# Masks of the local attention added by VectorE instead of TensorE, and the fifth product of a layer 2 step ahead of its second

### Which function is being tuned?

```python
def _attn_ref(q, k, v):                       # q, k, v: [2, 8, 576, 64]
    B, H, S, D = q.shape
    factor = 4
    scale = 1.0 / np.sqrt(D)
    def sm_attn(qq, kk, vv):
        s = scale * np.matmul(qq, kk.transpose(0, 1, 3, 2))
        s = s - np.max(s, axis=-1, keepdims=True)
        a = np.exp(s)
        a = a / (np.sum(a, axis=-1, keepdims=True) + 1e-09)
        return np.matmul(a, vv)
    # q_d, k_d, v_d: means over 4 neighbouring positions (144 of them)
    out_up = np.repeat(sm_attn(q_d, k_d, v_d), factor, axis=2)
    pos = np.arange(S)
    mask = np.abs(pos[:, None] - pos[None, :]) < factor
    scores = scale * np.matmul(q, k.transpose(0, 1, 3, 2))
    scores = np.where(mask, scores, -1000000000.0)
    ...
    return out_up + np.matmul(attn, v)

def _moe_ref(x, w_in, w_out):                 # x [1152, 512], w_in [512, 2048], w_out [2048, 512]
    h = x @ w_in
    g = np.where(h > 0.0, h, np.exp(np.minimum(h, 0.0)) - 1.0)
    return g @ w_out

def _moe2_ref(x, domain_probs, w1, w2):       # w1 [4, 512, 1024], w2 [4, 1024, 512]
    p = domain_probs / (domain_probs.sum(-1, keepdims=True) + 1e-09)
    for e in range(4):
        h = np.maximum(x @ w1[e], 0.0)
        out += p[:, e:e + 1] * (h @ w2[e])
```

### Which lines change?

Three things change. In the mixed blocks the zeros product and the mask products go; each local score starts its own columns, the waits for the pair's inputs move ahead of the last part of group 3, and VectorE adds a float32 mask to the local scores in PSUM before it takes their maximum. The masks are seven 64-column tiles that GpSimd copies from the band at the start. For pair 3 and the mixed pairs ScalarE, not VectorE, multiplies the pooled maximum by its scale, and in the mixed blocks the pooled reciprocals are taken in group 4's place instead of group 5's. In every step of layer 2 the fifth product and its sum come ahead of the second product and its low part.

```diff
--- before.py
+++ after.py
@@ -197,6 +197,7 @@
         o_pooled = sb1("o_pooled", [128, POOLED])
         x_sum = sb1("x_sum", [128, SEQ])
         band = sb1("band", [128, BAND_PAD + QT + WIN], BF16)
+        masks = sb1("masks", [128, SPANS[2][1] - SPANS[2][0] + 1, WIN])
         ident = sb1("ident", [128, 128])
         ident2 = sb1("ident2", [128, 128], BF16)
         zeros = sb1("zeros", [128, 512], BF16)
@@ -310,6 +312,18 @@
         def pooled_scale(u):
 
             return (HD ** -0.5 if isinstance(u, int) and u == 0 else 1.0) / FACTOR ** 2
+
+        def scaled_by_act(u):
+
+            return not isinstance(u, int) or u >= HALF_PAIRS - 1
+
+        def pooled_maxima(u, mode):
+
+            return u + 1 if mode == ALONE else 2 * u + 2 - HALF_PAIRS
+
+        def maxima(u, j):
+
+            return 2 * u + HALF_PAIRS - 1 + j if scaled_by_act(u) else 3 * u + j + 1
 
         def attnT_p_copies(u, mode):
 
@@ -455,14 +469,15 @@
                                          ident2[rows, rows], band_of(h, e0, e1), start=(n == 0), stop=False,
                                          skip_group_check=True)
 
-            def local_score(u, j, s, bank):
+            def local_score(u, j, s, bank, alone_in_cols=False):
 
                 at = WIN * (s - SPANS[j][0])
                 for h in range(2):
                     rows = slice(HD * h, HD * (h + 1))
                     last = nc.tensor.matmul(psum[part_of(h, j), bank, at:at + WIN],
                                             qT[slot(u)][rows, Q_AT[s]:Q_AT[s] + QT], kT[slot(u)][rows, WIN_AT[s]:WIN_AT[s] + WIN],
-                                            start=False, stop=(s == SPANS[j][1] - 1), skip_group_check=True)
+                                            start=alone_in_cols, stop=(alone_in_cols or s == SPANS[j][1] - 1),
+                                            skip_group_check=True)
                 if s == SPANS[j][1] - 1:
                     last.then_inc(scored, 1)
 
@@ -505,19 +520,13 @@
             def mixed_scores(u):
 
                 banks = [score_bank(u, j, MIXED) for j in range(3)]
-                pe.wait_ge(qTs_ready, u + 1)
-                pe.wait_ge(kTs_ready, u + 1)
-                nc.tensor.matmul(psum[:, banks[0], 0:64], zeros[:, 0:128], zeros[:, 0:64], start=True, stop=True)
                 for t in range(NPQ):
                     pooled_score(u, t)
                 first, second = range(*SPANS[1]), range(*SPANS[2])
-                band_masks(2, banks[2])
-                local_score(u, 2, second[0], banks[2])
-                band_masks(1, banks[1])
-                for n in range(1, len(second)):
-                    if n <= len(first):
-                        local_score(u, 1, first[n - 1], banks[1])
-                    local_score(u, 2, second[n], banks[2])
+                for n in range(len(second)):
+                    local_score(u, 2, second[n], banks[2], True)
+                    if n < len(first):
+                        local_score(u, 1, first[n], banks[1], True)
 
             def turn_attn(u, j, mode):
 
@@ -568,9 +577,11 @@
                                                 start=True, stop=True)
                 last.then_inc(mixed, 1)
 
-            def product(bank_cols, w_hi, w_lo, x_hi_, x_lo_, chunks, done):
+            def product(bank_cols, w_hi, w_lo, x_hi_, x_lo_, chunks, done, pair=None):
 
                 for n in range(chunks):
+                    if pair is not None and n == chunks - 1:
+                        scores_ready(pair)
                     nc.tensor.matmul(bank_cols, w_hi(n), x_hi_(n), start=(n == 0), stop=False)
                     nc.tensor.matmul(bank_cols, w_hi(n), x_lo_(n), start=False, stop=False)
                     last = nc.tensor.matmul(bank_cols, w_lo(n), x_hi_(n), start=False, stop=(n == chunks - 1))
@@ -585,7 +596,13 @@
                 else:
                     pe.wait_ge(y_added, Y_CREDIT + T1 * KC * w + g - 11)
 
-            def group1(w, b, g):
+            def scores_ready(u):
+
+                pe.wait_ge(out_free, 2 * u + OUT_CREDIT)
+                pe.wait_ge(qTs_ready, u + 1)
+                pe.wait_ge(kTs_ready, u + 1)
+
+            def group1(w, b, g, pair=None):
 
                 bank = MOE_BANKS[g % 4]
                 if g == 0:
@@ -595,7 +612,7 @@
                     bank_free1(w, g)
                     product(psum[:, bank, 0:N1],
                             lambda k: wa_hi[:, k, 128 * f:128 * (f + 1)], lambda k: wa_lo[:, k, 128 * f:128 * (f + 1)],
-                            lambda k: x_hi[:, k, t0:t0 + N1], lambda k: x_lo[:, k, t0:t0 + N1], KC, group_done)
+                            lambda k: x_hi[:, k, t0:t0 + N1], lambda k: x_lo[:, k, t0:t0 + N1], KC, group_done, pair)
                     return
                 tt, c = divmod(g - UP1, KC)
                 t0 = b * SEQ + N1 * tt
@@ -627,11 +644,12 @@
 
                 for g in range(GROUPS1):
                     if not isinstance(i, int) or g >= OPEN[0]:
-                        group1(i, 0, g)
+                        group1(i, 0, g, u if g == 3 else None)
+                    elif g == 3:
+                        scores_ready(u)
                     if g == 0 and not isinstance(i, int):
                         turn_in(u)
                     elif g == 3:
-                        pe.wait_ge(out_free, 2 * u + OUT_CREDIT)
                         mixed_scores(u)
                     elif g in (8, 10, 11):
                         turn_attn(u, (8, 10, 11).index(g), MIXED)
@@ -779,16 +797,17 @@
                     pe.wait_ge(y_added, YS_LAYER1 - 3 + p)
                     bank_free(3, p)
                     product2(bank(BANK_B, p), weight_sum(S2, p), token_sum(T2_), True, False, p6_done)
-                pe.wait_ge(y_lo_ready, Y_PARTS * b + 6)
-                pe.wait_ge(wa_lo_ready, KC * (w + 1))
-                for p in range(PAIRS2):
-                    pe.wait_ge(p1_copied, PAIRS2 * (v + BLOCKS7) + p + 1)
-                    product2(bank(BANK_A, p), weights(0, 1, p), tokens(1, 0), False, True, p2_done)
+                pe.wait_ge(y_lo_ready, Y_PARTS * b + 4)
                 pe.wait_ge(s_lo_ready, 3 * (j + BLOCKS7) + 2)
                 for p in range(PAIRS2):
                     pe.wait_ge(y_added, YS_LAYER1 - 1 + p)
                     bank_free(2, p)
                     product2(bank(BANK_C, p), weight_sum(S1, p), token_sum(T1_), True, False, p5_done)
+                pe.wait_ge(y_lo_ready, Y_PARTS * b + 6)
+                pe.wait_ge(wa_lo_ready, KC * (w + 1))
+                for p in range(PAIRS2):
+                    pe.wait_ge(p1_copied, PAIRS2 * (v + BLOCKS7) + p + 1)
+                    product2(bank(BANK_A, p), weights(0, 1, p), tokens(1, 0), False, True, p2_done)
                 for p in range(PAIRS2):
                     pe.wait_ge(u2_ready, PAIRS2 * (v + BLOCKS7) + p + 1)
                     product2(bank(BANK_B, p), weights(1, 0, p), tokens(0, 1), False, False, p7_done)
@@ -916,7 +935,13 @@
 
             def exponentiate(u, j, mode):
 
-                act.wait_ge(max_ready, 3 * u + j + 1)
+                if j == 0 and scaled_by_act(u):
+                    act.wait_ge(max_p_ready, pooled_maxima(u, mode))
+                    nc.scalar.activation(neg_max[:, STATS[0]], neg_max[:, STATS[0]], ACT.Copy, scale=pooled_scale(u)
+                                         ).then_inc(max_scaled, 1)
+                    act.wait_ge(max_scaled, u + 2 - HALF_PAIRS)
+                else:
+                    act.wait_ge(max_ready, maxima(u, j))
                 if mode == ALONE and u > 0:
                     act.wait_ge(attn_turned, 3 * (u - 1) + j + 1)
                 out, width, scale = (attn_p, POOLED, pooled_scale(u)) if j == 0 else (attn, WIN, 1.0)
@@ -1265,11 +1290,18 @@
                 else:
                     runs = ((STATS[j].start, score_bank(u, j, mode), STATS[j].stop - STATS[j].start),)
                 width = WIN if j else POOLED
+                if j and mode == MIXED:
+
+                    at, bank, n = runs[0]
+                    scores = psum[:, bank, 0:n * width]
+                    nc.vector.tensor_tensor(scores, scores, masks[:, j - 1:j - 1 + n, :].rearrange("p c k -> p (c k)"), ALU.add
+                                            ).then_inc(masked, 1)
+                    dve.wait_ge(masked, 2 * u + j - 2 * HALF_PAIRS)
                 for at, bank, n in runs:
                     nc.vector.tensor_reduce(neg_max[:, at:at + n], psum[:, bank, 0:n * width].rearrange("p (t k) -> p t k", t=n),
                                             X, ALU.max, negate=True).then_inc(max_ready if j else max_p_ready, 1)
-                if j == 0:
-                    dve.wait_ge(max_p_ready, u + 1 if mode == ALONE else 2 * u + 2 - HALF_PAIRS)
+                if j == 0 and not scaled_by_act(u):
+                    dve.wait_ge(max_p_ready, pooled_maxima(u, mode))
```

(32 more changed lines are left out.)

### What does the profiler show before the change?

How to read it: one execution, slowest core, us unless ns; L and a number is a source line. 1 busy time by engine, 2 the same in 40 slices (tenths; PEclk the granted TensorE clock), 3 DMA queues, 4 the chain that set the end, 5 groups by cost and what they waited for, 6 DMA issues and landing times.

```text
span 635.9 us, 13151 instructions
## 1 busy us (share of the span) xinstructions
PE 627.0 (99%) x4788; PEld 582.6 (92%) x4788; DVE 350.3 (55%) x787; ACT 284.2 (45%) x787; POOL 323.1 (51%) x278
## 2 busy tenths in 40 slices
PE   8999999999999999999999999999999999999998
PEld 5789999999999999989899899899899889989987
DVE  5966556464669767854365265255365355355352
ACT  5887565665768677543152152152142142242210
POOL 3785544444587999988065065064164163160200
PEclk9999999999999999999999999999999999999999
DMA  9873515151221322211011011022011021010012
GB/s 187 190 225 89 145 68 148 60 130 64 96 83 67 132 66 66 67 68 67 1 66 67 2 66 66 0 66 66 0 66 66 0 69 63 0 67 2 0 51 100
DMA packets 51636, 46.11 MB, mean 73 GB/s; under 512 B 31632, under 2 KB 34192, under 8 KB 51600
## 3 DMA queue, kind: packets, MB, share of 16 engines
q1 hardware_dynamic: 50416, 45.34, 24.2%
q10 hardware_dynamic: 1184, 0.30, 0.2%
HBM read 43.27 MB, written 2.36 MB: 72 GB/s over the span
## 4 chain that ended last, share of the span: by engine, by line
PE 94%; DVE 2%; POOL 2%; ACT 1%; issue 0%; DVEq 0%
PE psum L574 17%; PE psum L576 16%; PE psum L575 16%; PE psum L644 10%; PE psum L648 10%; PE psum L646 10%; PE psum L717 2%; PE psum L715 2%; PE psum L716 2%; POOL x_lo L1708 1%; PE psum L566 1%; PE psum L559 1%; PE psum L423 1%; PE psum L430 1%; PE psum L463 1%; PE psum L532 1%
## 5 line engine op out<-in xcount | busy, mean ns | idle before, releaser
L1692 POOL TENSOR_TENSOR wb_lo<-wb_raw,wb_hi 128x512 fp32r<-128x512 f32 x64 | 82.0, 1295 | 183.4 <-ACT wb_hi L959 183.4
L1500 DVE SCALAR_TENSOR_TENSOR o_acc<-psum,gate_now,o_acc 128x512 f32<-128x512 f32 (+1 forms) x73 | 54.2, 743 | 125.7 <-PE psum L576 125.4
L576 PE MATMUL psum<-wb_hi,h_lo 128*128 128x512 f32 (+1 forms) x292 | 113.0, 387 | 0.0
L575 PE MATMUL psum<-wb_lo,h_hi 128*128 128x512 f32 (+1 forms) x292 | 113.0, 387 | 0.0
L574 PE MATMUL psum<-wb_hi,h_hi 128*128 128x512 f32 (+1 forms) x292 | 112.7, 386 | 0.0
L1069 ACT ACTIVATE h_hi<-psum 128x320 fp32r<-128x320 f32 (+1 forms) x128 | 52.4, 412 | 87.5 <-DVE psum L1471 39.5
L1692 POOL TENSOR_TENSOR wa_lo<-wa_raw,wa_hi 128x512 fp32r<-128x512 f32 x60 | 77.5, 1315 | 16.5 <-ACT wa_hi L1000 16.5
L1075 ACT COPY sums<-psum 128x256 f32<-128x256 f32 (+1 forms) x32 | 12.8, 400 | 153.7 <-PE psum L648 153.7
L644 PE MATMUL psum<-x_hi,wa_hi 128*128 128x256 f32 (+2 forms) x228 | 67.3, 295 | 0.8 <-POOL x_lo L1708 0.8
L648 PE MATMUL psum<-x_hi,wa_lo 128*128 128x256 f32 (+2 forms) x228 | 67.4, 296 | 0.0
L646 PE MATMUL psum<-x_lo,wa_hi 128*128 128x256 f32 (+2 forms) x228 | 67.3, 295 | 0.0
(11 more groups left out here) (201 smaller groups left out, 1664.9 us busy)
## 6 DMA issues: line engine op xcount, KB each, us to landing
wa_raw<-in_moe_w_in SPq DMA_DIRECT2D x8, 1024.0 KB, 5.2
wb_raw<-in_moe_w_out SPq DMA_DIRECT2D x8, 1024.0 KB, 5.1
wa_raw<-in_moe_w SPq DMA_DIRECT2D x8, 1024.0 KB, 4.9
wb_raw<-in_moe_w SPq DMA_DIRECT2D x8, 1024.0 KB, 5.1
out<-o_acc SPq DMA_DIRECT2D x8, 256.0 KB, 2.0
v_win<-in_v SPq DMA_DIRECT2D x20, 80.0 KB, 3.6
q_in<-in_q SPq DMA_DIRECT2D x10, 144.0 KB, 4.3
v_in<-in_v SPq DMA_DIRECT2D x5, 288.0 KB
```

The costliest lines, as they stand in the source:

```text
L575: nc.tensor.matmul(bank_cols, w_hi(n), x_lo_(n), start=False, stop=False)
L576: last = nc.tensor.matmul(bank_cols, w_lo(n), x_hi_(n), start=False, stop=(n == chunks - 1))
L1500: nc.vector.scalar_tensor_tensor(o_acc[:, m, cols], psum[:, DOWN2_BANKS[(MT * half + m + n) % 2], cols], gate_now[:, m:m + 1], o_acc[:, m, ...
L1692: nc.gpsimd.tensor_tensor(lo[:, c, :], raw[:, c, :], hi[:, c, :].bitcast(F32), ALU.subtract).then_inc(lo_ready, 1)
```

### How long did it take before?

| what | value |
| --- | --- |
| time, median of 3 runs | 637.81 us (637.73 to 638.41) |
| profiled execution | 637.67 us, span 635.9 us, granted clock 1.00 |
| TensorE (PE) busy | 627.0 us, 99% of the span |
| VectorE (DVE) busy | 350.3 us, 55% |
| ScalarE (ACT) busy | 284.2 us, 45% |
| GpSimd (POOL) busy | 323.1 us, 51% |
| chain that ended last | PE 94%, DVE 2%, POOL 2%, ACT 1% |
| row maxima of a mixed pair, third block | 0.41 us over 256 columns, 0.55 us over 384 |
| GpSimd before its first sum, which starts at 9.75 us | 6.83 us idle, until a load lands |

### What did the forecast say?

The prediction took TensorE, busy for 99% of the span, to bound the kernel. It summed 1.2 + 0.45 + 0.78 = 2.4 us off 637.81 us, giving 635.4 us, with 634.4 to 636.8 us as the range.

### Did it help?

The edit hardly moved the run time (-0.18%).

The changed kernel takes 636.89 us (median of 22 runs, 635.95 to 640.45); the kernel before, run beside it, takes 638.34 us (median of 22, 637.73 to 642.02). The ratio is 0.9982 with a 95% interval of 0.9973 to 0.9990: 1.15 us less, between 0.64 and 1.72. The prediction said 2.4 us less, a ratio of 0.9962. The medians are 1.45 us apart; three executions of the changed kernel, 638.49, 639.82 and 640.45 us, pull its mean up, and their mean granted clock was 0.997, 0.997 and 0.995 where the other nineteen had 0.999 or 1.00. The profiled execution of the changed kernel took 637.41 us, in a span of 635.6 us.

What follows compares the result with a forecast made beforehand.

Steps and rivals of the forecast that it cites:

- Layer 2, 0.78 us: Step (0, 1) of layer 2: the fifth product fills the second product's 0.78 us wait for a low part; other steps neutral.
- The mixed blocks, 0.3 us each: Four mixed blocks: dropping the zeros product and eight mask products gains 0.3 us a block, 1.2 us in all.
- The load moved to VectorE and ScalarE: Mixed blocks: mask adds give VectorE about 1 us more; 0.69 us of slack stays open after ScalarE's 0.2 us copy.
- The forecast's way to a slower kernel: Mixed blocks: adds cost 1.92 us ahead of the ELU chain, TensorE waits 1.23 us a block: 640.3 us; slower, chance 0.03.
- The pooled scale of pair 3, 0.45 us: Attention before the blocks: a short ScalarE copy replaces the fourth pair's 0.74 us multiply on the path, giving back about 0.45 us.
- The start, taken as fixed: Ahead of layer 1: no term for a varying start; only the attention's 0.45 us gain was counted there.
- The time before and the range: Whole kernel: 637.81 us before the change, 635.4 us after it, with 634.4 to 636.8 us as the range.

### Why was the prediction wrong: right on layer 2, too large on the blocks and at the start?

The prediction was 2.4 us less (0.38%), as 1.2 us in the mixed blocks, 0.45 us in the attention before them and 0.78 us in layer 2, with 635.4 us as the likeliest time. Measured were 1.15 us less (ratio 0.9982, interval 0.9973 to 0.9990), and 1.45 us between the medians, 638.34 and 636.89 us; the changed kernel run again beside a new set of runs of the kernel before had 636.42 and 638.09 us, a ratio of 0.9971 (0.9960 to 0.9982). The direction was right; two of the three terms were too large, and the time that they were taken from, 637.81 us, was 0.53 us below what the kernel before took over 22 runs.

The main cause of what was gained: TensorE, busy for 99% of the span, has 1.60 us less from layer 1's first matmul on. This is the same in two traces of the changed kernel (593.59 and 593.61 us to the last eviction, before 595.19), and it is made of 0.82 us in layer 2, where TensorE no longer waits for a low part, and 0.78 us in the mixed blocks, where it no longer issues 36 products. At the start nothing measurable was gained. A kernel's own time less the time at which layer 1 begins was 599.59 us before and 598.01 us in both traces of the changed kernel. The medians less those numbers put layer 1's start at an estimated 38.75 and 38.50 us before and at 38.88 and 38.41 us after in the two comparisons: no difference that the scatter would let one see. The ratio of the first comparison shows less than 1.60 us because three of the 22 executions took 638.49 to 640.45 us at a granted clock of 0.995 to 0.997.

- **Layer 2, 0.78 us: right.** TensorE waited for a low part ahead of the second product of one step, and the fifth product, which needs earlier parts, fills that gap. With that part of the change alone the stretch from layer 2's first sum product to the last eviction went from 374.54 to 373.72 us, 0.82 us less, and the wait went from the trace. In the other steps the order is neutral, as forecast: no wait came in its place.
- **The mixed blocks, 0.3 us each: mis-sized.** The blocks gave 0.25, 0.18, 0.17 and 0.13 us, and 0.05 us ahead of the first, 0.78 us where 1.2 us was forecast. The forecast was 0.3 us a block for the zeros product and the eight masks together; with the zeros product at the 0.14 us that it was seen to hold TensorE, 0.16 us was left for the masks. The masks are worth about that: 0.14 us a block (30.79 us with masks and zeros, 30.65 with the zeros alone, the waits for the pair's inputs moved ahead in the latter too). The zeros product is the part that was mis-sized: worth 0.04 us, not 0.14. With it put back the time from group 3's last matmul to the first pooled score is 0.27 us, without it 0.23, where two matmuls of the same form stand 0.13 apart. TensorE loses about 0.1 us in going from whole-array products to 64 x 64 ones in either case. The Trainium skill, TensorEngine Tiling (Array Packing), Key Properties, says that a change of tiling mode (the way the array is cut into tiles) drains TensorE; the trace agrees, with that 0.10 us.
- **The load moved to VectorE and ScalarE: right.** That the adds cost no more than the row maxima, and that the slack ahead of group 8 takes them, held. The two adds took 0.42 and 0.56 us, the row maxima 0.41 and 0.55, the scale on ScalarE 0.21 us, and the slack ahead of group 8 fell from 0.69 to 0.47 us without TensorE waiting anywhere in the blocks. The forecast's way to a slower kernel, adds of twice that length all ahead of the ELU chain, did not come about.
- **The pooled scale of pair 3, 0.45 us: the step that failed.** The forecast took a multiply of 0.74 us on VectorE off the path to layer 1 and put a short copy on ScalarE in its place. From the start of pair 3's pooled row maximum to layer 1's first matmul it was 10.49 to 10.77 us in four traces with the multiply, and 10.42 us with the copy in the one trace whose chain held no load: 0.07 to 0.35 us, and 0.08 us against the pair of traces below. ScalarE's first exponential did come sooner, 0.88 us after the start of the row maximum instead of 1.14, but VectorE's next row maximum, which the following exponentials need, hardly did: 1.97 us after it instead of 2.02. VectorE's timeline with the scaling on ScalarE (the second trace of the changed kernel):

```profile
28.60 0.61 DVE L1301 TENSOR_REDUCE neg_max<-psum 128x3 f32<-128x432 f32 x1 [0.78 <-PE psum L501]
...
29.32 0.19 DVE L1313 RECIPROCAL recip<-sums_eps 128x6 f32<-128x6 f32 x1
29.83 0.82 DVE L1338 TENSOR_TENSOR x_sum<-psum,o_pooled 128x288 f32<-128x288 f32 x2 [0.32 <-issue]
30.57 0.42 DVE L1301 TENSOR_REDUCE neg_max<-psum 128x4 f32<-128x256 f32 x1
```

and with the scaling on VectorE (the old code, with only mask copies added):

```profile
28.14 0.61 DVE L1270 TENSOR_REDUCE neg_max<-psum 128x3 f32<-128x432 f32 x1 [0.76 <-PE psum L487]
28.78 0.46 DVE L1274 TENSOR_SCALAR neg_max<-neg_max 128x3 f32<-128x3 f32 x1
...
29.45 0.80 DVE L1307 TENSOR_TENSOR x_sum<-psum,o_pooled 128x288 f32<-128x288 f32 x2
30.16 0.41 DVE L1270 TENSOR_REDUCE neg_max<-psum 128x4 f32<-128x256 f32 x1
```

Where the 0.46 us operation has gone, VectorE stands idle for 0.32 us ahead of its next add, for nothing that the profile names; such a stretch of 0.31 or 0.32 us is in all four traces with ScalarE's scaling and in none of the four without. And the multiply had 0.74 us in the one trace that the forecast read, 0.44 to 0.58 us in the other three: it ended each time within 0.04 us of the end of a GpSimd operation beside it (last section), and the forecast read the longest of four. With the scale of pair 3 back on VectorE the kernel took 636.58 us, between 636.42 and 636.89 us of the two comparisons of the changed kernel.
- **The start, taken as fixed: wrong.** The forecast read one trace, whose layer 1 began at 38.08 us, the earliest of eight; with the attention's old code it began at 38.58 and 38.64 us in two others, and with the change at 38.54 to 40.06 us. Two things move it. In four traces (38.54, 38.85, 39.40 and 40.06 us) the chain to layer 1 ran through a load. In the other four (38.08, 38.58, 38.64 and 39.02 us) no load is in the chain, and what differs first is the six transposes of q at the very start: in the earliest they took 0.69 us and the first pooled scores began at 7.36 us, in the other three 1.17 to 1.19 us and 8.21 to 8.30 us, at a granted clock of 1.00 in the profile's rows of all four. Two rows, of the kernel before and of the same kernel with the mask copies alone:

```profile
4.88 0.69 PE L430 MATMUL psum<-ident,q_in 96*128 96x96 f32 x6
...
5.31 1.19 PE L431 MATMUL psum<-ident,q_in 96*128 96x96 f32 x6
```

The mask copies were suspected of the 1.32 us between the first two traces and cleared of it: alone in the old kernel they gave a ratio of 1.0002 (0.9993 to 1.0011), they end 6.0 us before GpSimd gets its data, and without them its first sum was nearly as late (10.51 us against 10.88). The two traces compared first differed by 1.32 us at the start because one had the quick transposes and no load in its chain, and the other a load that took 6.39 us; a reader of them alone would have blamed the copies.
- **The time before and the range.** Of the 1.49 us between the likeliest time and the median, 0.53 us is the time before, taken from three runs, 0.42 us the blocks and up to 0.45 us the pooled scale, less 0.04 us that layer 2 gave above its term; the rest, 0.13 us or somewhat more, is not to be told from the scatter of the start. The range, 634.4 to 636.8 us, was too narrow for a start that scatters by a microsecond.

What stays open: why VectorE stands idle for those 0.32 us; why the loads land when they do; why the first transposes take 0.7 us in one execution and 1.2 in another; why the first mixed block gained 0.07 us more than the next; whether the changed start code has such long executions more often (a granted clock of 0.997 or less in 6 of 56 executions with it and in 2 of 69 with the old one, the clocks of the first 22 of the kernel before being unknown: too few to tell); and whether the change itself moves layer 1's start by up to some 0.3 us either way, which neither the traces nor the intervals of about 0.1% can tell.

### What carries over to other kernels?

Price a product that is taken away by the start-to-start time of its neighbours with it and without it, not by the stretch in which its rows stand: small products overlap, and one that sits where TensorE changes the shape of its tiles may cost a third of its own pitch. Before a difference between two traces is explained, split it at a point behind the start-up; the part behind repeats to 0.03 us here as long as the clock is full, and the part ahead scatters by up to 1.5 us, about the whole gain. And a saved operation on a serial path is worth what the next engine in the path starts sooner, not its own length, and that length should be read from more than one trace.

### What did the runs show of the hardware?

A load that lands late can cost more than its delay. In the trace with the copies moved, the first weights' load took 7.39 us from its issue to landing, and TensorE stood idle for 1.98 us ahead of its last mix; the granted clock then fell from full speed (2.4 GHz) to half (1.2 GHz) for some 3 us: it is 0.50 from 38.5 to 41.5 us and 1.00 again from 42. The stretches of the timeline (length in us, busy time and count of PE, PEld, DVE, ACT and POOL, granted clock, DMA share, GB/s), then three of TensorE's rows:

```profile
36.00:38.00 2.00, 0.06 (x1) 0.00 (x0) 0.84 (x2) 1.11 (x3) 0.41 (x1) 1.00 1.05 330
38.00:40.00 2.00, 1.97 (x48) 1.63 (x48) 0.97 (x1) 1.50 (x3) 1.80 (x2) 0.62 1.08 121
40.00:42.00 2.00, 2.00 (x15) 1.94 (x9) 0.82 (x2) 1.36 (x3) 2.00 (x3) 0.52 0.81 111
42.00:44.00 2.00, 2.00 (x17) 2.00 (x16) 1.85 (x2) 1.98 (x5) 1.94 (x3) 1.00 0.09 18
```

```profile
38.03 0.83 PE L568 MATMUL psum<-y_acc,v_sum 72*64 72x144 f32 x8 [1.98 <-ACT attnT L963]
...
40.71 0.44 PE L639 MATMUL psum<-x_hi,wa_lo 128*128 128x288 f32 x1
40.95 0.44 PE L637 MATMUL psum<-x_hi,wa_hi 128*128 128x288 f32 x1
```

Matmuls of layer 1 stand 0.24 us apart there, and 0.13 at full clock. The Trainium skill, TensorE: Matmul & The Clock Gate, What's actually happening, describes a gate that passes half of the clock's pulses when TensorE has not been busy; the trace agrees, with the granted clock of 0.52 after the idle stretch. From layer 1's start on this execution took 594.44 us instead of 593.6, and the 0.84 us lie ahead of the first mixed scores (7.34 us instead of 6.51), where TensorE waits for nothing: that is the price of the clock behind that point, besides a start of 40.06 us. In the seven other traces the idle stretch ahead of the last mix was 0.66 to 0.89 us and the clock stayed at 1.00. The execution took 638.93 us where the median of that kernel is 636.40, at a mean granted clock of 0.997. The other executions with 0.995 to 0.997 took 638.49 to 640.45 us; they were not traced, so that they are of the same kind is likely, not shown.

A small VectorE operation can last as long as the GpSimd operation beside it. The multiply of the pooled maximum by its scale, 3 columns, stands 40 times in the eight traces. In 25 of them it took 0.17 to 0.19 us. In the other 15 it took 0.44 to 1.02 us, and each of these ended 0.02 to 0.04 us after a GpSimd operation that was running beside it. Beside the multiply of pair 3 GpSimd had these, in the kernel before (the multiply ran from 27.94 to 28.68 us) and in the same kernel with the mask copies (28.78 to 29.24 us):

```profile
27.93 0.72 POOL L1679 TENSOR_TENSOR v_part<-h_spare 72x256 f32<-72x256 f32 x1
...
28.49 0.72 POOL L1680 TENSOR_TENSOR v_part<-h_spare 72x256 f32<-72x256 f32 x1
```

In the mixed blocks of the kernel before the multiply took 0.72 us three times and 1.00 us once, so the change took more from VectorE there than its 3 columns suggest. No run moved GpSimd's work alone, so the tie rests on these 15 coincidences.
